# Three engine programs for a pair-product expert layer without loops, and one weight block's low part made earlier

## Chip, cores and metric

One Trainium2 chip, one of its cores. The metric is the device time of one launch in microseconds. The kernel before has a median of 757.08 us over three runs.

## The reference

Three stages follow each other: banded attention, a layer of eight experts of which each token takes one, and a layer of four experts that all tokens take. The change is in the last one, for 1,536 tokens of width 512 and a hidden width of 1,024:

```python
def _moe2_ref(x, domain_probs, w1, w2):
    p = domain_probs / (domain_probs.sum(-1, keepdims=True) + 1e-09)
    out = np.zeros((N, D), dtype=np.float32)
    for e in range(E):                      # E = 4
        h = np.maximum(x @ w1[e], 0.0)
        out += p[:, e:e + 1] * (h @ w2[e])
    return out
```

## The kernel before

Each expert is cut into two halves of its hidden width (`m` is the expert, `half` the half), and each half into two steps `b` of six token tiles. A step on TensorE (PE) is a first product (`later_products`, 84 matmuls at line 2576) and then a second product (`later_outputs`, 126 matmuls at line 2623). Both products are built of seven block products each, named P1 to P7, over sums and differences of 2x2 blocks (Strassen's scheme in Winograd's form). The weight operands of the second product are the blocks and sums called "left" (two blocks, for P1 and P2), T3 (P7), T2 (P6), T1 (P5), T4 (P4) and B22 (P3). P1, P7, P6, P2, P5, P4, P3 is their order on PE.

Every operand is held as a high part and a low part, so each block product is 18 matmuls for three token tiles: high times high, high times low weights (`w2l`, `t2r` or `t3r`), and low (`slot_lo`) times high weights. ScalarE (ACT) makes the high parts of the weights (`second_high`, line 1280, into `w2h`), VectorE (DVE) their low parts (`second_low`, line 1975), and GpSimd (POOL) makes the sums behind T3, T1 and T4 (lines 998, 1000, 1002) and most low parts of the hidden layer (line 982). These weight parts are made once for each half, in its step b = 0. In step b = 1 the same engines prepare the first product's weights of the next half. VectorE also reads each finished tile of the second product out of PSUM into `X` (`read`, line 2034).

What is made in which order is written out by hand. Each engine runs its own list of instructions, and semaphores order them: `w2_hi` counts the high parts, `w2_lo` the low parts. The tables `SECOND_PART` (for PE) and `count` in `second_low` (for VectorE) say which count belongs to which part. SyncE reloads the raw weights when the last low part of a half is made and the later step's products are through.

The first half of expert 0 has code of its own. Its second half is `later_unit(0, 1)`. After it PE runs a hardware loop over m = 1, 2, 3 (line 2636). ScalarE (line 1385) and VectorE (line 2147) loop over m = 1, 2 and have the last expert written out. Inside a loop the counts that an engine waits for are computed in registers. The halves are called units below: (m, half). There are seven of these later units, (0, 1) to (3, 1).

Of the kernel before, what the change touches and what calls it, by code (L numbers as in the profile page):

```python
# [32 lines left out]
def build(nc, q, k, v, n_global, n_local, w_skip, w_gate, m1_w1, m1_w2, probs, m2_w1, m2_w2, out, t_d, xz_d):  # L33
# [8 lines left out]
    E2 = m2_w1.shape[0]  # L42
# [18 lines left out]
    with ctx:  # L61
# [486 lines left out]
        LOW = {"P1": 1, "P6": 2, "P5": 3, "P4": 4, "P3": 5}  # L548
        FIRST_HIGH = {"P1": 1, "P2": 1, "P6": 2, "P4": 2, "P7": 3, "P3": 4, "P5": 5}
        FIRST_LOW = {"P1": 1, "P2": 1, "P6": 2, "P4": 2, "P7": 3, "P5": 4, "P3": 5}  # L550
        SECOND_PART = {"P7": 1, "P1": 2, "P2": 2, "P6": 3, "P5": 4, "P4": 5, "P3": 6}
        SUM_BANK = (2, 6, 7)
        SIDE_BANK = (3, 4, 5)

# [462 lines left out]
        def _(act):  # L1017
# [137 lines left out]
            for b in range(1, NBL):  # L1155
                kind, e, half = blocks[b]
# [105 lines left out]
            def second_high(m, half, name):  # L1262
                if name == "T3":
                    act.wait_ge(t_made, pool_sums(m, half, 1))
                    here, from_ = w2h[:, 4, :, :], t3f
                elif name == "left":
                    act.wait_ge(left_ld, by_next(m, half, 16, 16))
                    here, from_ = w2h[:, 0:2, :, :].rearrange("p a k d -> p (a k) d"), raw2[:, :, 0:256]
                elif name == "T2":
                    act.wait_ge(w_sum, by_next(m, half, 4, 1))  # L1270
                    here, from_ = w2h[:, 5, :, :], raw2[:, 0:2, 0:256]
                elif name == "T1":
                    act.wait_ge(t_made, pool_sums(m, half, 2))
                    here, from_ = w2h[:, 3, :, :], raw2[:, 0:2, 256:512]
                elif name == "T4":
                    act.wait_ge(t_made, pool_sums(m, half, 3))
                    here, from_ = w2h[:, 6, :, :], raw2[:, 2:4, 0:256]
                else:
                    here, from_ = w2h[:, 2, :, :], raw2[:, 2:4, 256:512]
                act.activation(here, from_, ACT.Copy).then_inc(w2_hi, 1)  # L1280
# [18 lines left out]
            def later_step(m, half, b, last):  # L1299
                more = b and not last  # L1300
                for f in range(2):
                    wait(act, pool_lo, by_new(m, half, b, 5, 0))
                    act.wait_ge(prod, by_step(m, half, b, 14, 1 + f))
                    act.activation(c11[:, f, :], ps[:, f, 0:HT], ACT.Copy).then_inc(copied, 1)  # L1304
                    if b == 0 and f == 0:
                        second_high(m, half, "T3")
                if b == 0:
                    second_high(m, half, "left")
                elif more:
                    act.wait_ge(prod, by_step(m, half, b, 14, 4))  # L1310
                    first_high(m, half, "left")
                act.wait_ge(added, by_step(m, half, b, 6, 2))
                act.activation(c11, c11, ACT.Relu).then_inc(relus, 1)
                for f in range(2):
                    act.wait_ge(prod, by_step(m, half, b, 14, 5 + f))
                    act.activation(c21[:, f, :], ps[:, f, 0:HT], ACT.Copy).then_inc(copied, 1)
                    if f == 0:
                        if b == 0:
                            second_high(m, half, "T2")
                        act.wait_ge(relus, by_new(m, half, b, 2, 1))  # L1320
                        act.activation(slot_hi[0][:, :, :], c11, ACT.Copy).then_inc(hd_hi, 1)
                for f in range(2):
                    act.wait_ge(prod, by_step(m, half, b, 14, 7 + f))
                    act.activation(c22[:, f, :], ps[:, 4 + f, 0:HT], ACT.Copy).then_inc(copied, 1)
                if b == 0:
                    second_high(m, half, "T1")
                    second_high(m, half, "T4")
                    second_high(m, half, "B22")
                act.wait_ge(s_new, sums(m, half, b, 1))
                act.activation(c22, c22, ACT.Relu).then_inc(relus, 1)  # L1330
                act.wait_ge(relus, by_new(m, half, b, 2, 2))
                act.activation(slot_hi[1][:, :, :], c22, ACT.Copy).then_inc(hd_hi, 1)
                act.wait_ge(s_new, sums(m, half, b, 2))
                act.activation(slot_hi[2][:, :, :], slot_f[2], ACT.Copy).then_inc(hd_hi, 1)
                act.wait_ge(s_new, sums(m, half, b, 3))
                act.activation(slot_hi[3][:, :, :], slot_f[3], ACT.Copy).then_inc(hd_hi, 1)
                act.wait_ge(s_new, sums(m, half, b, 4))
                act.wait_ge(m2y, multiplied(m, half, b, 3))
                act.activation(slot_hi[0][:, :, :], ps[:, 0:2, 0:HT], ACT.Relu).then_inc(hd_hi, 1)
                if more:  # L1340
                    first_high(m, half, "T24")
                act.wait_ge(s_new, sums(m, half, b, 5))
                act.wait_ge(m2y, multiplied(m, half, b, 6))
                act.activation(slot_hi[2][:, :, :], c21, ACT.Copy).then_inc(hd_hi, 1)
                if more:
                    first_high(m, half, "T3")
                act.wait_ge(m2y, multiplied(m, half, b, 9))
                act.activation(slot_hi[3][:, :, :], c11, ACT.Copy).then_inc(hd_hi, 1)
                if more:
                    first_high(m, half, "B22")  # L1350
                    first_high(m, half, "T1")
# [30 lines left out]
            kind_high(1, 2)  # L1382
            first_unit()
            later_unit(0, 1)
            with act.Fori(1, E2 - 1) as m:
                later_unit(m, 0)
                later_unit(m, 1)
            later_unit(E2 - 1, 0)
# [3 lines left out]
        def _(dve):  # L1392
# [212 lines left out]
            with dve.Else():  # L1605
# [24 lines left out]
                with dve.Fori(0, NI) as i:  # L1630
                    at_tile = i * per_tile + head0
                    count = [0]
# [139 lines left out]
            for b in range(1, NBL):  # L1772
                kind, e, half = blocks[b]
# [182 lines left out]
                    dve.scalar_tensor_tensor(X[:, t, :], ps[:, 6 + k % 2, :], p_, X[:, t, :], ALU.mult, ALU.add).then_inc(acc_done, 1)  # L1956

            def second_low(m, half, name):
                count = {"T3": 1, "left": 2, "T2": 3, "T1": 4, "T4": 5, "B22": 6}[name]
                dve.wait_ge(w2_hi, second_part(m, half, count))  # L1960
                if name == "T3":
                    here, from_, high = t3r[:, :, :], t3f, w2h[:, 4, :, :]
                elif name == "left":
                    here, from_ = w2l[:, 0:2, :, :].rearrange("p a k d -> p (a k) d"), raw2[:, :, 0:256]
                    high = w2h[:, 0:2, :, :].rearrange("p a k d -> p (a k) d")
                elif name == "T2":
                    dve.wait_ge(t_made, pool_sums(m, half, 3))
                    here, from_, high = t2r[:, 0:2, 0:256], raw2[:, 0:2, 0:256], w2h[:, 5, :, :]
                elif name == "T1":
                    here, from_, high = t2r[:, 0:2, 256:512], raw2[:, 0:2, 256:512], w2h[:, 3, :, :]  # L1970
                elif name == "T4":
                    here, from_, high = t2r[:, 2:4, 0:256], raw2[:, 2:4, 0:256], w2h[:, 6, :, :]
                else:
                    here, from_, high = w2l[:, 2, :, :], raw2[:, 2:4, 256:512], w2h[:, 2, :, :]
                dve.tensor_tensor(here, from_, high.bitcast(F32), ALU.subtract).then_inc(w2_lo, 1)  # L1975

            def second_t2(m, half):
                dve.wait_ge(t_made, pool_sums(m, half, 2))
                dve.wait_ge(w2_lo, second_part(m, half, 2))
                dve.tensor_tensor(raw2[:, 0:2, 0:256], raw2[:, 2:4, 256:512], raw2[:, 0:2, 256:512], ALU.subtract).then_inc(w_sum, 1)  # L1980
# [37 lines left out]
            def later_step(m, half, b, last):  # L2018
                more = b and not last
# [25 lines left out]
                if b == 0:  # L2045
                    second_low(m, half, "left")
                    second_t2(m, half)
                    second_low(m, half, "T2")
                elif more:
                    first_low(m, half, "left")  # L2050
                    first_sums(m, half, 1)
                    first_sums(m, half, 2)
# [36 lines left out]
                for i in (3, 4, 5):  # L2089
                    for k in range(3):  # L2090
                        read(i, k)
                if b == 0:
                    second_low(m, half, "B22")
                elif more:
                    first_low(m, half, "T24")
                for k in range(3):
                    read(6, k)
# [46 lines left out]
            v_low(2)  # L2144
            first_unit()
            later_unit(0, 1)
            with dve.Fori(1, E2 - 1) as m:
                later_unit(m, 0)
                later_unit(m, 1)
            later_unit(E2 - 1, 0)  # L2150
# [3 lines left out]
        def _(pe):  # L2154
# [255 lines left out]
            for b in range(NBL):  # L2410
                kind, e, half = blocks[b]
# [221 lines left out]
                products(0, 0, b, True)  # L2633
                outputs(0, 0, b, True)
            later_unit(0, 1, True)
            with pe.Fori(1, E2) as m:
                later_unit(m, 0)
                later_unit(m, 1)

# [29 lines left out]
```

## Time and profile before

| | us |
|---|---|
| median of three runs | 757.08 (755.54 to 758.09) |
| the profiled execution | 756.28 |
| its span, first to last instruction | 754.5 |
| PE busy in the span | 727.3 (96%) |
| VectorE busy | 592.2 (78%) |
| ScalarE busy | 384.1 (51%) |
| GpSimd busy | 259.8 (34%) |

The difference of 1.8 us between execution and span lies around the first and the last instruction. PE's mean granted clock is 0.989 of full speed. Times in the sections below are microseconds from the span's start. The later units run from 306.7 us on.

### The profile page before, as it was taken

What the parts mean: (1) busy time and instruction counts of PE and PEld (TensorE: products, weight loads), DVE (VectorE), ACT (ScalarE), POOL (GpSimd) and SP (SyncE); (2) the same over time, 40 slices, a digit from 0 to 9 for tenths busy, and PEclk for the clock granted to TensorE, in tenths of its full rate; (3) what the DMA queues carried; (4) which work ended last, traced back from release to release, by engine and by line L of the source; (5) the groups of instructions that cost most, each with busy time, mean ns of one, the idle gap of its engine ahead of it and who ended that gap; (6) DMA issues with size and microseconds to landing.
All of it is one profiled execution on the core that took longest, in us unless ns stands there. A gap on an engine that the chain in (4) does not pass through costs nothing.

```text
span 754.5 us, 13727 instructions
## 1 busy us (share of the span) xinstructions
PE 727.3 (96%) x4938; PEld 676.2 (90%) x4938; DVE 592.2 (78%) x1154; ACT 384.1 (51%) x634; POOL 259.8 (34%) x220
## 2 busy tenths in 40 slices
PE   8999999999999999999999999999999979999995
PEld 5999997688888988999999999989999979999995
DVE  6767676999899877588897987958879775798954
ACT  4666665689888543525434452442543435164240
POOL 4011000227165400341640642524174051435455
PEclk9999999999999999999999999989999998999999
DMA  9869951799997100100300200110030020001022
GB/s 157 182 180 266 245 165 44 250 386 384 324 305 142 56 1 1 56 1 1 112 1 1 83 30 2 56 59 1 1 113 1 1 84 31 2 0 57 1 84 84
DMA packets 89692, 74.53 MB, mean 99 GB/s; under 512 B 52754, under 2 KB 66068, under 8 KB 89620
## 3 DMA queue, kind: packets, MB, share of 16 engines
q1 hardware_dynamic: 85620, 64.97, 28.7%
q0 software_dynamic: 3456, 8.43, 4.2%
q8 instruction: 49, 0.80, 0.5%
q10 hardware_dynamic: 544, 0.13, 0.1%
q14 instruction: 23, 0.19, 0.1%
HBM read 67.19 MB, written 6.33 MB: 97 GB/s over the span
## 4 chain that ended last, share of the span: by engine, by line
PE 93%; DVE 3%; issue 2%; ACT 1%; POOL 1%; DMA 0%; POOLq 0%; DVEq 0%; SPq 0%
PE ps L2623 28%; PE ps L2576 28%; PE ps L2404 12%; PE ps L2544 4%; PE ps L2510 4%; PE ps L2203 3%; PE ps L2212 3%; PE ps L2228 3%; PE ps L2227 2%; PE ps L2177 2%; PE ps L2246 1%; PE ps L2377 1%; PE ps L2236 1%; DVE w2l L1975 1%; POOL out L987 1%
## 5 line engine op out<-in xcount | busy, mean ns | idle before, releaser
L2576 PE MATMUL ps<-xs,w1s 128*128 128x384 f32 x1176 | 212.0, 340 | 7.6 <-issue 7.6
L2576 PEld LDWEIGHTS ps<-xs,w1s 128*128 128x128 f32 x1176 | 208.1, 192 | 9.0 <-issue 8.9
L982 POOL TENSOR_TENSOR slot_lo<-shared,slot_hi 128x768 fp32r<-128x768 f32 x56 | 107.2, 1915 | 196.4 <-DVE shared L2072 96.3
L2034 DVE SCALAR_TENSOR_TENSOR X<-ps,prn,X 128x256 f32<-128x256 f32 x294 | 128.1, 477 | 24.8 <-PE ps L2623 24.7
L2623 PE MATMUL ps<-w2h,slot_lo 128*128 128x256 f32 x588 | 119.8, 285 | 0.1
L2623 PE MATMUL ps<-w2h,slot_hi 128*128 128x256 f32 x588 | 118.1, 282 | 0.0
L2623 PEld LDWEIGHTS ps<-w2h,slot_lo 128*128 128x128 f32 x588 | 91.3, 191 | 1.7 <-POOL slot_lo L982 1.1
L2623 PEld LDWEIGHTS ps<-w2h,slot_hi 128*128 128x128 f32 x588 | 91.9, 191 | 0.0
L1304 ACT ACTIVATE shared<-ps 128x384 f32<-128x384 f32 x28 | 13.8, 491 | 111.4 <-PE ps L2576 111.3
L1403 DVE TENSOR_TENSOR piece_lo<-ring,piece_hi 128x1024 fp32r<-128x1024 f32 x48 | 56.3, 1218 | 3.0 <-ACT piece_hi L1026 3.0
L2623 PE MATMUL ps<-w2l,slot_hi 128*128 128x256 f32 x252 | 51.5, 286 | 6.6 <-DVE w2l L1975 6.6
L1474 DVE CUSTOM_DVE_ANT_0 area<-ps,shared 128x256 f32<-128x256 f32 (+1 forms) x96 | 34.7, 399 | 24.3 <-PE ps L2203 22.4
L1055 ACT ACTIVATE area<-area,shared 128x256 f32<-128x256 f32 (+1 forms) x96 | 41.6, 482 | 18.2 <-DVE shared L1474 18.2
L2623 PE MATMUL ps<-t2r,slot_hi 128*128 128x256 f32 x252 | 50.7, 283 | 0.0
L1026 ACT ACTIVATE piece_hi<-ring 128x1024 fp32r<-128x1024 f32 x48 | 48.1, 1060 | 0.0
L2623 PEld LDWEIGHTS ps<-w2l,slot_hi 128*128 128x128 f32 x252 | 39.1, 192 | 8.0 <-DVE w2l L1975 8.0
L2623 PEld LDWEIGHTS ps<-t2r,slot_hi 128*128 128x128 f32 x252 | 39.2, 191 | 0.0
L2044 DVE TENSOR_TENSOR shared<-ps,shared 128x384 f32<-128x384 f32 x28 | 15.2, 553 | 28.1 <-PE ps L2576 28.0
L2404 PE MATMUL ps<-piece_hi,xT_r 128*128 128x512 f32 x128 | 36.0, 404 | 0.6 <-ACT xT_r L1141 0.6
L2228 PE MATMUL ps<-X,raw 128*128 128x65 f32 x192 | 35.4, 273 | 0.0
L2404 PE MATMUL ps<-piece_hi,hT_r 128*128 128x512 f32 x128 | 35.1, 397 | 0.0
L907 POOL DMA_INDIRECT area<-ys_d,tok_i x8 | 12.3, 1534 | 59.6 <-DVE tok_i L1566 33.4
(252 smaller groups left out, 1448.8 us busy)
## 6 DMA issues: line engine op xcount, KB each, us to landing
ring<-in_moe_w SPq DMA_DIRECT2D x24, 1024.0 KB, 14.2
raw<-in_moe_w SPq DMA_DIRECT2D x9, 1024.0 KB, 5.1
shared<-in_moe_w SPq DMA_DIRECT2D x8, 1024.0 KB, 14.6
raw<-in_moe_w SPq DMA_DIRECT2D x14, 512.0 KB, 4.0
X<-in_v SPq DMA_DIRECT2D x16, 192.0 KB, 3.3
ys_d<-X SPq DMA_DIRECT2D x8, 384.0 KB, 3.3
X<-in_k SPq DMA_DIRECT2D x14, 192.0 KB, 4.0
shared<-in_q SPq DMA_DIRECT2D x14, 192.0 KB, 4.2
```

Of the source, the lines that this page charges most:

```text
L982: pool.tensor_tensor(slot_lo[j][:, :, :], from_, slot_hi[j][:, :, :].bitcast(F32), ALU.subtract).then_inc(pool_lo, 1)
L1026: act.activation(unit(piece_hi[b % NHI], x), unit(piece_raw[b % NR], x), ACT.Copy).then_inc(p_hi, 1)
L1055: act.activation(part, part, ACT.Exp, bias=nmax[:, u % 3 * 2 + h:u % 3 * 2 + h + 1], scale=-1.0).then_inc(ex_done, 1)
L1403: dve.tensor_tensor(unit(piece_lo[b % NR], x), unit(piece_raw[b % NR], x), unit(piece_hi[b % NHI], x).bitcast(F32), ALU.subtract).then_inc ...
L1474: dve.tensor_tensor_reduce(p_sb[u % 3][:, 2 * h + c0:2 * h + 2, :].rearrange("p a k -> p (a k)"), ps[:, h, c0 * P:2 * P], nbias[:, head, l ...
L2034: dve.scalar_tensor_tensor(X[:, t, d0:d0 + 256], ps[:, bank, c0:c0 + 256], p_, X[:, t, d0:d0 + 256], ALU.mult, ALU.add).then_inc(acc_done, 1)
L2228: mm = pe.matmul(out_, pt_sb[u % 3][:, 2 * h + 1, :], vn[b][:, i, h, :], start=(i == 0), stop=True)
L2404: mm = pe.matmul(ps[:, bank, :], src[xp][:, c0 + c, :], w[wp][:, c, :], start=(x == 0 and c == 0 and not (kind == "B" and half)), stop=(x ...
L2510: mm = pe.matmul(out_, w1s[:, wp, WI[name], c, f * P:(f + 1) * P], xs[:, 3 * b:3 * b + 3, xp, XI[name], c, :], start=(not onto and x == 0 ...
L2544: mm = pe.matmul(ps[:, 6 + k % 2, :], h_, w2s[:, wp, c, :], start=(x == 0 and c == 0), stop=(x == 2 and c == 3))
L2576: mm = pe.matmul(out_, w1s[:, wp, WI[name], c, f * P:(f + 1) * P], xs[:, 3 * b:3 * b + 3, xp, XI[name], c, :], start=(not onto and x == 0 ...
L2623: mm = pe.matmul(out_, h_[:, c, k * P:(k + 1) * P], w_, start=(fresh and x == 0 and c == 0), stop=(x == 2 and c == 1), skip_group_check=no ...
```

## The change

Two things change. The loops over the experts on the three compute engines become Python loops, so that each expert's instructions are written out and every wait has a constant. And block B22 of the second product's weights moves: its high part on ScalarE from behind T4 to behind "left", its low part on VectorE from behind the reads of P4's tiles to a place ahead of T2, which lies within the step's first product. The counts for PE and VectorE follow.

```diff
-        SECOND_PART = {"P7": 1, "P1": 2, "P2": 2, "P6": 3, "P5": 4, "P4": 5, "P3": 6}
+        SECOND_PART = {"P7": 1, "P1": 2, "P2": 2, "P3": 3, "P6": 4, "P5": 5, "P4": 6}
@@ ScalarE, later_step
                 if b == 0:
                     second_high(m, half, "left")
+                    second_high(m, half, "B22")
...
                     second_high(m, half, "T1")
                     second_high(m, half, "T4")
-                    second_high(m, half, "B22")
...
-            with act.Fori(1, E2 - 1) as m:
+            for m in range(1, E2 - 1):
@@ VectorE
-                count = {"T3": 1, "left": 2, "T2": 3, "T1": 4, "T4": 5, "B22": 6}[name]
+                count = {"T3": 1, "left": 2, "B22": 3, "T2": 4, "T1": 5, "T4": 6}[name]
...
                     second_t2(m, half)
+                    second_low(m, half, "B22")
                     second_low(m, half, "T2")
...
-                if b == 0:
-                    second_low(m, half, "B22")
-                elif more:
+                if more:
                     first_low(m, half, "T24")
...
-            with dve.Fori(1, E2 - 1) as m:
+            for m in range(1, E2 - 1):
@@ TensorE
-            with pe.Fori(1, E2) as m:
+            for m in range(1, E2):
```

On PE, at the end of unit (0, 1) and the start of expert 1. `xs` and `w1s` are the first product's operands. Before:

```order
L2623 MATMUL ps<-w2h,slot_lo_103 128x256 x2
L2636 UNCONDITIONAL_BRANCH
L2636 ISA
L2576 MATMUL ps<-xs,w1s 128x384 x12
L2557 ISA
L2576 MATMUL ps<-xs,w1s 128x384 x12
L2559 ISA
L2576 MATMUL ps<-xs,w1s 128x384 x6
L2559 REGISTER_ALU
```

The end of the same loop's body, behind which PE goes back to its start or out of it:

```order
L2623 MATMUL ps<-w2h,slot_lo_103 128x256 x2
L2636 REGISTER_ALU
L2636 COMPARE_AND_BRANCH
L61 UNCONDITIONAL_BRANCH
```

In the changed kernel the register, loop and branch instructions are gone. Between the last matmul of one expert and the first of the next nothing is left, and only the branch at the program's end stays.

On VectorE, step b = 0 of unit (0, 1), from the "left" low part to the end of the step's reads. The rows at L1975 are the low parts. Before:

```order
L1975 TENSOR_TENSOR w2l<-raw_50,w2h 128x1024
L1980 TENSOR_TENSOR raw_50<-raw_50 128x2x256
L1975 TENSOR_TENSOR t2r<-raw_50,w2h 128x2x256
L2056 TENSOR_TENSOR area<-ps,area 128x384 x2
...
L2034 SCALAR_TENSOR_TENSOR X<-ps,prn,X 128x256 x9
L1975 TENSOR_TENSOR w2l<-raw_50,w2h 128x512
L2034 SCALAR_TENSOR_TENSOR X<-ps,prn,X 128x256 x3
```

After:

```order
L1975 TENSOR_TENSOR w2l<-raw_50,w2h 128x1024
L1980 TENSOR_TENSOR raw_50<-raw_50 128x2x256
L1975 TENSOR_TENSOR w2l<-raw_50,w2h 128x512
L1975 TENSOR_TENSOR t2r<-raw_50,w2h 128x2x256
L2057 TENSOR_TENSOR area<-ps,area 128x384 x2
...
L2034 SCALAR_TENSOR_TENSOR X<-ps,prn,X 128x256 x12
```

The low part of B22 (`w2l`, 128x512) now stands between the sum at L1980 and the low part of T2, and the twelve reads that follow T4's low part are unbroken.

## Rows read from the trace of the kernel before

**Rows 1.** The chain that ended last, by engine.
```profile
PE 93%; DVE 3%; issue 2%; ACT 1%; POOL 1%; DMA 0%; POOLq 0%; DVEq 0%; SPq 0%
```

**Rows 2.** Waits of PE: who was waited for, us, times, longest.
```profile
PE ps L2576 <- issue: 7.6, 4, 3.0
PE ps L2623 <- DVE w2l L1975: 6.6, 7, 0.9
```

**Rows 3.** Stretches: length, busy us by engine, PE clock, DMA share, GB/s.
```profile
321.24:337.82 16.58, 15.64 (x128) 15.22 (x127) 14.80 (x28) 3.64 (x5) 7.78 (x4) 1.00 0.00 1
382.02:398.67 16.65, 15.69 (x128) 15.22 (x127) 14.87 (x28) 3.63 (x5) 7.78 (x4) 1.00 0.01 1
413.24:428.31 15.07, 15.07 (x127) 15.07 (x127) 13.36 (x26) 6.25 (x9) 9.10 (x6) 1.00 0.16 51
428.31:442.87 14.56, 14.56 (x86) 14.56 (x86) 12.22 (x18) 9.89 (x17) 6.08 (x4) 1.00 0.26 94
...
489.14:509.77 20.63, 17.86 (x87) 17.36 (x87) 12.19 (x18) 9.88 (x17) 6.37 (x4) 0.83 0.18 67
...
616.87:639.08 22.21, 17.34 (x87) 17.02 (x87) 11.32 (x18) 9.89 (x17) 5.76 (x4) 0.85 0.19 64
```

**Rows 4.** The chain in order of time, at the loop's turns: start, us, what.
```profile
489.14 2.12 issue
...
493.59 0.66 issue
...
616.87 3.01 issue
...
621.37 1.86 issue
```

**Rows 5.** Timeline of PE, second product of unit (1, 1), b = 0.
```profile
451.54 0.40 PE L2623 MATMUL ps<-t2r,slot_hi 128*128 128x256 f32 x2
451.95 0.50 PE L2623 MATMUL ps<-w2h,slot_lo 128*128 128x256 f32 x2
...
455.99 0.40 PE L2623 MATMUL ps<-w2h,slot_hi 128*128 128x256 f32 x2
457.33 0.50 PE L2623 MATMUL ps<-w2l,slot_hi 128*128 128x256 f32 x2 [0.94 <-DVE w2l L1975]
457.67 0.40 PE L2623 MATMUL ps<-w2h,slot_lo 128*128 128x256 f32 x2
```

**Rows 6.** Timeline of VectorE in the same step.
```profile
430.76 1.77 DVE L1975 TENSOR_TENSOR t3r<-small,w2h 128x512 fp32r<-128x512 f32 x1
...
434.70 0.69 DVE L1980 TENSOR_TENSOR raw<-raw 128x512 f32<-128x512 f32 x1
436.80 0.69 DVE L1975 TENSOR_TENSOR t2r<-raw,w2h 128x512 fp32r<-128x512 f32 x1 [1.40 <-POOL raw L1002]
437.71 0.56 DVE L2056 TENSOR_TENSOR area<-ps,area 128x384 f32<-128x384 f32 x1 [0.21 <-PE ps L2576]
438.75 0.56 DVE L2056 TENSOR_TENSOR area<-ps,area 128x384 f32<-128x384 f32 x1 [0.48 <-PE ps L2576]
...
456.59 0.68 DVE L1975 TENSOR_TENSOR w2l<-raw,w2h 128x512 fp32r<-128x512 f32 x1
```

**Rows 7.** Timeline of ScalarE in the same step.
```profile
430.81 1.05 ACT L1280 ACTIVATE w2h<-raw 128x1024 fp32r<-128x1024 f32 x1
433.50 0.85 ACT L1313 ACTIVATE shared<-shared 128x768 f32<-128x768 f32 x1 [1.64 <-DVE shared L2044]
```

**Rows 8.** Timeline of GpSimd in the same step.
```profile
430.29 1.70 POOL L1000 TENSOR_TENSOR raw<-raw 128x512 f32<-128x512 f32 x1 [1.21 <-DMA raw<-in_moe_w]
435.48 1.29 POOL L1002 TENSOR_TENSOR raw<-raw 128x512 f32<-128x512 f32 x1 [3.48 <-DVE raw L1980]
...
454.12 1.85 POOL L982 TENSOR_TENSOR slot_lo<-shared,slot_hi 128x768 fp32r<-128x768 f32 x1
```

**Rows 9.** DMA queue that fetches instructions, whole span: packets, MB, share.
```profile
q8 instruction: 49, 0.80, 0.5%
```

## The prediction

> **What bounds the kernel now.** I read the chain of waits first: 93% of it is PE [rows 1], so the time is PE's own work plus the places where PE stands still. The list of PE's waits names these places, and only two entries in it are over 1.2 us: 7.6 us in four waits on "issue", ahead of matmuls of the first product, and 6.6 us in seven waits on VectorE's `w2l` at line 1975, ahead of the second product [rows 2]. The reader is to see that the change has one part for each entry.
>
> Next I cut the later units into stretches. An undisturbed first product takes 14.56 us and an undisturbed second product (step b = 1) 15.07 us, both with PE busy throughout at the full granted clock [rows 3]. The step b = 0 takes 16.58 or 16.65 us for the same 126 matmuls, and two first products take 20.63 and 22.21 us at a mean clock of 0.83 and 0.85 [rows 3]. These two begin at 489.14 and 616.87 us, where PE's loop turns back from expert 1 to 2 and from 2 to 3. The chain in order of time shows issue gaps of 2.12 and 0.66 us at the first turn and of 3.01 and 1.86 us at the second [rows 4].
>
> **Part 1, PE's loop written out.** The price of a turn is the whole excess of its stretch, not the gaps alone: 20.63 - 14.56 = 6.07 us and 22.21 - 14.56 = 7.65 us, together 13.72 us [rows 3]. Of that 2.78 + 4.87 = 7.65 us are gaps [rows 4]. The other 6.07 us are matmuls at a lower granted clock. The clock was 1.00 in the stretches ahead, PE then stood still, and the mean of the stretch falls to 0.83; at the 1.2 GHz level a matmul takes longer than at the 2.4 GHz one. With no gap there is no reason for the clock to fall, so I take both shares back. The lower bound is the gaps alone, 7.65 us.
>
> The gap itself is PE without instructions. Going back, it needs code that it left some 120 us earlier, and instructions come by DMA in 49 packets on a queue of their own [rows 9]. Entering the loop from straight code, at 367.46 us, shows no such wait, nor does any other border of units: all four issue waits lie at the two turns [rows 2, 4]. Straight code therefore pays nothing for its fetches, and I cost the added instructions at zero. What covers them is PE's own work, 14.56 or 15.07 us per product. If that cover failed, it would show as issue waits at many places.
>
> Does the pause hide something that is late next? At the four borders of later units without a turn everything that a new expert or half needs (weights, sums, VectorE's low parts) is there in time: the first product from 428.31 us on is one of them and takes 14.56 us [rows 3]. So nothing takes the pause's place.
>
> The loops of ScalarE and VectorE turn once each, while PE is in its own gap, so they are worth nothing by themselves. Their register work goes too. The step b = 0 takes 16.58 us where the code is straight and 16.65 us in the loop [rows 3]; four units are in both loops, so this is 4 x 0.07 = 0.3 us.
>
> **Part 2, B22 early.** PE does the first two matmuls of P3 at 455.99 us and the next pair at 457.33 us, 1.34 us later. Its pace is one pair in 0.24 us, so 1.10 us are lost. The pair after comes 0.34 us later instead of 0.24, another 0.10 us [rows 5]. That is 1.20 us for each of seven units, 8.4 us. The bounds are the idle time that the profile books, 6.6 us [rows 2], and the whole difference to step b = 1, 1.51 to 1.58 us for each unit, 11.0 us [rows 3]. I take 8.4, since the rest of the difference is elsewhere: PE also pauses in P5 for a `slot_lo` (0.41 us from 451.54 to 451.95 instead of 0.24 [rows 5]), and there the change does nothing.
>
> What the moved work costs at its new place: on VectorE the low part takes 0.68 us [rows 6]. VectorE idles 1.40 us between the sum at 434.70 and T2's low part at 436.80, since it waits for GpSimd's sum at line 1002 [rows 6]. B22's low part goes into this gap. On ScalarE the high part (another half of the 1.05 us for "left", so some 0.55 us, an estimate from that row) goes into the 1.64 us ahead of 433.50 [rows 7]; in unit (0, 1) that idle time is shorter but still longer than the copy. It then leaves the row of three copies later in the step, which is no loss. No DMA is moved. SyncE waits for the sixth low part, now T4's, but it waits for products of step b = 1 as well, which come later.
>
> One contact is new. VectorE's op that began at 430.76 took 1.77 us, not 0.69, and GpSimd's at 430.29 took 1.70, not 1.29 [rows 6, 8]. They overlap and seem to take turns. B22's low part would now stand beside GpSimd's sum at 435.48 [rows 8]. If GpSimd waits for it, its sum ends some 0.4 us later (1.70 - 1.29), T2's low part starts at 437.2 and ends at 437.9, and the first add at 437.71 comes about 0.2 us late; the second add has 0.48 us of idle time ahead of it and catches up [rows 6]. PE asks for these adds only in P3 of the first product, the last of its seven blocks, at about 428.31 + 6 x 2.08 = 440.8 us. So this contact costs nothing on the path.
>
> The Trainium skill has this as a rule (page "SBUF — State Buffer", section "Who interferes with whom"): a VectorE instruction with two SBUF inputs and a GpSimd instruction that reads SBUF exclude each other, and whoever came first blocks the other. By it every unit would lose the 0.4 us if the wait lay on the path, 7 x 0.4 = 2.8 us. The long rows agree with the rule, but the idle time behind them takes its price up.
>
> What is late next in P3? Its third part needs `slot_lo` from GpSimd, ready at 454.12 + 1.85 = 455.97 us [rows 8]. Without the wait PE asks for it at 455.99 + 0.48 = 456.47 us [rows 5]. The slack is 0.5 us, small but there.
>
> **Sum.** 13.72 + 8.4 + 0.3 = 22.4 us. The profiled execution took 756.28 us, so 733.9. The median of the runs is 0.80 us above it, which gives 734.7. I forecast 734.3, between the two.
>
> **Rivals.**
> - *GpSimd takes the wait's place.* If its last `slot_lo` comes over 0.5 us later, because the early B22 pushes its chain, PE stops at P3's third part and returns up to the 1.20 us in seven units. For it: the slack is small and P5's low part is already late [rows 5]. Against it: between 436.8 and 454 us GpSimd waits several times for results of VectorE and ScalarE that the move doesn't touch, so a delay of 0.4 us there is absorbed. Time 734.3 + 8.4 = 742.7, or about 738 if half comes back. Chance 8%.
> - *Only the gaps go.* The clock stays low for another reason around these borders: 756.3 - 7.65 - 8.4 - 0.3 = 739.9 us, 740.3 on the middle basis. Against it: it is 1.00 at every other border. Chance 4%.
> - *The residue goes too.* Less work for VectorE in the second product also ends the small pauses in P4 and P5, so that b = 0 costs 15.07 us: 734.3 - 7 x (1.58 - 1.20) = 731.6 us. Against it: VectorE's order up to P4 is the same. Chance 5%.
> - *The slower side: straight code starves.* PE would wait at the packets of its code, with a gap like the turns' smallest, 0.66 us, plus as much again for the clock. From 367 us to the end PE takes some 380 us at one packet per 15 to 17 us, so 25 packets and 33 us: 734.3 + 33 = 767. It decides from 17 starved packets on. Against it: the loop is longer than one or two packets, so the same packets are fetched in it now, and none shows a wait. Chance 2%. By the Trainium skill (page "Runtime: NRT & Kernel Launch", section "Instruction fetch mechanics") crossing such a block is mostly hidden, and a taken branch is what stalls; on both the trace agrees, with four issue waits, all at the turns.
> - *The change doesn't do what it says.* The P3 wait stays because the high part of B22 is late and holds VectorE. It would be 742.7 again, and the idle time on both engines speaks against it. Chance 1%.
>
> **How the numbers follow.** The forecast has 80%. It holds the sum with its errors of about 1 us and the spread of the runs shown, 755.5 to 758.1, so 732.5 to 736.5. To hold eight in ten the range reaches down to the residue rival, 731.6, and up to half of the GpSimd rival, 738. A measurement of this kernel tells about 0.3% (2.3 us) from no change. Every case but the starving one, and a stray mishap, is far beyond that: faster 97%, same 1%, slower 2%.
>
> **What would show it.** No issue wait of PE at the two turns, and first products of 14.56 us at a clock of 1.00 in all seven units. No wait on `w2l`, second products of b = 0 at 15.4 us. VectorE's `w2l` (128x512) right behind the sum at line 1980, in the idle time ahead of T2, with GpSimd's line 1002 at up to 1.7 us. A wait of PE on `slot_lo` in P3, a clock under 1.00, or issue waits at regular distances would show the forecast wrong.

## The result, and the profile after

The changed kernel takes 740.09 us (median of four runs, 739.63 to 740.88) against 757.17 us before (median of four runs); the ratio is 0.978 with a 95% interval of 0.976 to 0.980. It is faster by 17.1 us. The forecast was 734.3 us with a range of 731.6 to 738.0, so it missed: the time lies 2.1 us above the range. It happens to be within 0.2 us of what the prediction gave for its rival "only the gaps go", 739.9 or 740.3 us, but the rows below show another mechanism than that rival's. The profiled execution took 739.89 us, its span is 738.1 us. The span fell by 16.4 us where the sum had 22.4.

The chain of waits by engine, which answers to [rows 1], has become less simple:

```profile
PE 82%; DVE 6%; POOL 4%; SPq 2%; issue 2%; ACT 2%; DMA 0%; POOLq 0%; DVEq 0%
```

PE's own share is 82% where it was 93%, and VectorE and GpSimd have come in. PE's list of waits [rows 2] says where. Both entries of before are gone and a new one heads it:

```profile
PE ps L2622 <- POOL slot_lo L982: 3.3, 14, 0.4
PE ps L2202 <- DVE ql L1454: 1.3, 2, 1.2
```

Fourteen waits on GpSimd's `slot_lo`, two in each of the seven units, 3.3 us together. Lines 2575 and 2622 are what 2576 and 2623 were.

The stretches, which answer to [rows 3]: step b = 0 of unit (0, 1), its second product; both products of (1, 1); and the two units that had the loop's turns. Columns are as in [rows 3].

```profile
321.50:337.95 16.45, 15.85 (x128) 15.34 (x127) 15.26 (x28) 4.52 (x6) 7.75 (x4) 1.00 0.01 1
...
427.89:442.45 14.56, 14.56 (x86) 14.56 (x86) 12.41 (x18) 9.36 (x16) 6.83 (x4) 1.00 0.29 95
442.45:458.56 16.11, 15.67 (x128) 15.20 (x127) 14.92 (x28) 4.17 (x6) 7.76 (x4) 1.00 0.00 1
488.19:502.75 14.56, 14.56 (x86) 14.56 (x86) 12.42 (x18) 9.35 (x16) 6.78 (x4) 1.00 0.29 93
502.75:518.86 16.11, 15.69 (x128) 15.22 (x127) 14.92 (x28) 4.18 (x6) 7.77 (x4) 1.00 0.01 2
608.79:623.35 14.56, 14.56 (x86) 14.56 (x86) 12.42 (x18) 9.35 (x16) 6.25 (x4) 1.00 0.29 93
```

The two first products at the former turns take 14.56 us at a clock of 1.00. That is the whole 13.7 us of the loop term, the clock's share with it. The second products of b = 0 take 16.11 us and not 15.4. That is the miss: 0.5 us came back in five of the units, and less than 0.2 in the first and the last, where 1.20 was forecast for each.

The queue that fetches instructions, which answers to [rows 9], has seven packets less than before, so written-out code did not bring more of them:

```profile
q8 instruction: 42, 0.69, 0.4%
```

On PE the pause at P3 is gone, but there are two others, in P6 and P5 (timeline of PE, unit (1, 1), to be read beside [rows 5]):

```profile
446.81 0.40 PE L2622 MATMUL ps<-t2r,slot_hi 128*128 128x256 f32 x2
447.40 0.50 PE L2622 MATMUL ps<-w2h,slot_lo 128*128 128x256 f32 x2 [0.20 <-POOL slot_lo L982]
...
451.55 0.40 PE L2622 MATMUL ps<-t2r,slot_hi 128*128 128x256 f32 x2
452.19 0.50 PE L2622 MATMUL ps<-w2h,slot_lo 128*128 128x256 f32 x2 [0.24 <-POOL slot_lo L982]
```

From one pair to the next it is 0.59 us in P6 and 0.64 in P5, where the pace is 0.24. In P5 it was 0.41 before [rows 5], and in P6 there was no such pause (timeline of PE, kernel before):

```profile
447.22 0.40 PE L2623 MATMUL ps<-t2r,slot_hi 128*128 128x256 f32 x2
447.46 0.40 PE L2623 MATMUL ps<-w2h,slot_lo 128*128 128x256 f32 x2
```

The chain in order of time leads to the P6 pause:

```profile
427.89 10.42 PE ps L2575 x60
438.36 0.33 issue
438.69 1.02 DVE area L2057 x2
439.81 0.96 DVE shared L2060
440.76 0.94 DVE shared L2063 x2
441.73 0.97 DVE area L2065
442.72 0.85 ACT slot_hi L1334
443.60 0.06 DVE slot_lo L2069
443.67 0.81 issue
444.48 0.96 DVE shared L2073
445.44 0.07 issue
445.51 1.85 POOL slot_lo L982
447.40 1.94 PE ps L2622 x14
```

The chain leaves PE in the first product and runs from VectorE's first add at 438.69 us to the operand of P6, with one op of ScalarE at 442.72 and GpSimd's `slot_lo` at its end. VectorE's list is busy from that add up to 445.43 us, without idle time that anything could catch up in. So that first add matters after all. VectorE's and GpSimd's timelines around it, which answer to [rows 6] and [rows 8], show why it is late. VectorE:

```profile
430.29 0.68 DVE L1975 TENSOR_TENSOR t3r<-small,w2h 128x512 fp32r<-128x512 f32 x1
...
433.95 0.69 DVE L1980 TENSOR_TENSOR raw<-raw 128x512 f32<-128x512 f32 x1
434.56 0.68 DVE L1975 TENSOR_TENSOR w2l<-raw,w2h 128x512 fp32r<-128x512 f32 x1
436.50 2.26 DVE L1975 TENSOR_TENSOR t2r<-raw,w2h 128x512 fp32r<-128x512 f32 x1 [1.26 <-POOL raw L1002]
438.69 1.01 DVE L2057 TENSOR_TENSOR area<-ps,area 128x384 f32<-128x384 f32 x2
```

GpSimd:

```profile
434.72 1.68 POOL L1002 TENSOR_TENSOR raw<-raw 128x512 f32<-128x512 f32 x1 [2.59 <-DVE raw L1980]
436.37 1.84 POOL L982 TENSOR_TENSOR slot_lo<-shared,slot_hi 128x768 fp32r<-128x768 f32 x1
```

B22's low part is in the idle time, as forecast, and GpSimd's sum beside it takes 1.68 us instead of 1.29, as forecast. T2's low part takes 2.26 us instead of 0.69. GpSimd's next op, its low part for P1, started at 436.37 us, ahead of VectorE's at 436.50, and ran to 438.21. In the kernel before, GpSimd's op came 0.08 us after VectorE's at 436.80 [rows 6] (timeline of GpSimd, kernel before):

```profile
436.88 2.32 POOL L982 TENSOR_TENSOR slot_lo<-shared,slot_hi 128x768 fp32r<-128x768 f32 x1
```

The two have changed places, and the first add came 10.8 us into the step (438.69 - 427.89) instead of 9.4 (437.71 - 428.31).

GpSimd's low part for P1 needs two things: its own sum at line 1002 to be done, and the high part of the same operand from ScalarE (`slot_hi`). ScalarE's rows, the kernel before and then the changed one:

```profile
435.97 0.83 ACT L1321 ACTIVATE slot_hi<-shared 128x768 fp32r<-128x768 f32 x1
435.22 0.83 ACT L1322 ACTIVATE slot_hi<-shared 128x768 fp32r<-128x768 f32 x1
```

Before, `slot_hi` was ready at 436.80 us, 0.03 us after GpSimd's sum had ended (436.77), and GpSimd had to wait for it while VectorE started. Now it is ready at 436.05 us and the longer sum ends at 436.40, so GpSimd goes straight on.

### The profile page after: what moved, and what is told of

Same layout as the page of the kernel before. It is cut to its first block, busy times and chain, and to the rows that moved or that the text cites. A ratio compares the mean times of both kernels' runs of the same rounds, so it can differ in the third digit from the quotient of the medians.

```text
span 738.1 us, 12836 instructions
## 1 busy us (share of the span) xinstructions
PE 721.7 (98%) x4938; PEld 671.4 (91%) x4938; DVE 597.6 (81%) x1154; ACT 384.3 (52%) x634; POOL 260.2 (35%) x220
## 4 chain that ended last, share of the span: by engine, by line
PE 82%; DVE 6%; POOL 4%; SPq 2%; issue 2%; ACT 2%; DMA 0%; POOLq 0%; DVEq 0%
PE ps L2575 24%; PE ps L2622 22%; PE ps L2403 12%; PE ps L2543 4%; PE ps L2509 4%; POOL slot_lo L982 4%; PE ps L2202 3%; PE ps L2211 3%; PE ps L2227 3%; PE ps L2226 2%; PE ps L2176 2%; PE ps L2245 1%; DVE area L2057 1%; PE ps L2376 1%; DVE area L2065 1%
## 5 line engine op out<-in xcount | busy, mean ns | idle before, releaser
L2575 PE MATMUL ps<-xs,w1s 128*128 128x384 f32 x1176 | 206.2, 334 | 0.0
L2575 PEld LDWEIGHTS ps<-xs,w1s 128*128 128x128 f32 x1176 | 203.5, 188 | 0.1
L982 POOL TENSOR_TENSOR slot_lo<-shared,slot_hi 128x768 fp32r<-128x768 f32 x56 | 103.7, 1852 | 196.3 <-DVE shared L2073 105.1
L1474 DVE CUSTOM_DVE_ANT_0 area<-ps,shared 128x256 f32<-128x256 f32 (+1 forms) x96 | 34.7, 399 | 24.3 <-PE ps L2202 22.4
L1975 DVE TENSOR_TENSOR t2r<-raw,w2h 128x512 fp32r<-128x512 f32 x21 | 30.9, 1471 | 8.8 <-POOL raw L1002 8.8
L881 POOL CAST kh<-kh 128x480 fp32r<-128x480 f32 (+2 forms) x9 | 4.9, 543 | 80.9 <-DVE kl L1449 80.9
## 6 DMA issues: line engine op xcount, KB each, us to landing
shared<-in_moe_w SPq DMA_DIRECT2D x8, 1024.0 KB, 14.6
```

The costliest lines, as they stand in the source:

```text
L982: pool.tensor_tensor(slot_lo[j][:, :, :], from_, slot_hi[j][:, :, :].bitcast(F32), ALU.subtract).then_inc(pool_lo, 1)
L1474: dve.tensor_tensor_reduce(p_sb[u % 3][:, 2 * h + c0:2 * h + 2, :].rearrange("p a k -> p (a k)"), ps[:, h, c0 * P:2 * P], nbias[:, head, l ...
L2575: mm = pe.matmul(out_, w1s[:, wp, WI[name], c, f * P:(f + 1) * P], xs[:, 3 * b:3 * b + 3, xp, XI[name], c, :], start=(not onto and x == 0 ...
```

## The experiments

My theory after this: the loop term was right, and the B22 term lost most of its value since GpSimd now comes first. The rivals: the written-out code costs something elsewhere; the extra 0.68 us on VectorE is itself the delay; the order of the two ops is off the path.

### Each half of the change alone

**Loops written out, B22 late** (`loops_only`):

```diff
-            with act.Fori(1, E2 - 1) as m:
+            for m in range(1, E2 - 1):
-            with dve.Fori(1, E2 - 1) as m:
+            for m in range(1, E2 - 1):
-            with pe.Fori(1, E2) as m:
+            for m in range(1, E2):
```

> The kernel before with the three loops written out and nothing else; B22's low part stays behind the reads of P4. Theory (the loop term of the prediction was right, and the B22 term was mis-sized): 757.2 - 13.7 - 0.3 = 743.2 us, all seven units with the 1.2 us pause at P3, no issue wait, a granted clock of 1.00. Rival (the two parts give each other something, for instance the turn's pause had hidden DMA or VectorE work that is now late): over 744.5 us, with a stretch of a first product over 14.6 us.

Measured: 744.76 us, 0.984 of the kernel before (0.980 to 0.988). The total is 1.6 us over the theory's and just past the 744.5 from which I had counted the rival. The four runs are 743.7, 743.8, 745.7 and 745.9 us, and the profiled one is 743.68. But the rival's own mark, a first product over 14.6 us, isn't there: every first product is at its undisturbed length. One of the seven units shows something else:

```profile
382.72:399.29 16.57, 15.63 (x128) 15.24 (x127) 14.79 (x28) 3.64 (x5) 7.78 (x4) 1.00 0.00 1
...
443.49:460.83 17.34, 15.92 (x128) 15.28 (x127) 15.56 (x29) 4.24 (x6) 7.76 (x4) 1.00 0.00 1
490.47:505.03 14.56, 14.56 (x86) 14.56 (x86) 11.17 (x18) 9.89 (x17) 6.83 (x4) 1.00 0.31 97
612.00:626.56 14.56, 14.56 (x86) 14.56 (x86) 11.17 (x18) 9.89 (x17) 6.75 (x4) 1.00 0.27 92
```

Six second products of b = 0 take 16.57 us, one takes 17.34. In that one unit GpSimd came first without any change to B22. Its timeline and then VectorE's:

```profile
436.07 1.29 POOL L1002 TENSOR_TENSOR raw<-raw 128x512 f32<-128x512 f32 x1 [3.49 <-DVE raw L1980]
437.47 1.85 POOL L982 TENSOR_TENSOR slot_lo<-shared,slot_hi 128x768 fp32r<-128x768 f32 x1
```

```profile
437.82 2.05 DVE L1975 TENSOR_TENSOR t2r<-raw,w2h 128x512 fp32r<-128x512 f32 x1 [1.83 <-POOL raw L1002]
```

So the order of the two is a race that the kernel before won by 0.08 us. Losing it costs 0.77 us in that unit (17.34 - 16.57). That unit explains part of the excess. The later units also begin 0.7 us later than in the kernel before (307.38 against 306.66 us), and 756.28 - 13.7 - 0.3 + 0.8 + 0.7 = 743.8 us is the profiled run. Why two of the runs are 2 us slower still is open, since there is no trace of them.

**B22 moved, loops kept** (`b22_only`): the change without the three hunks above.

> The changed kernel with its three loops put back, so that only B22's two parts are moved. Theory: no wait on w2l at P3, but steps b = 0 of some 16.1 us (16.45 where the code is straight) with pauses at P6 and P5 for slot_lo, 0.5 us less than before for each unit: 757.2 - 3.5 = 753.7 us. Rival (the move is worth its 8.4 us and the loss in the changed kernel comes from the written-out code): 748.8 us.

Measured: 754.98 us, 0.997 (0.994 to 0.999). By the ratio that is 2.4 us faster, by the medians beside it (756.74) 1.8, where the theory had 3.5. It is 1.3 us over the theory's 753.7 and 6.2 over the rival's 748.8. The turns are there (issue waits of 10.3 us in this execution) and so are the new pauses, in twelve waits:

```profile
PE ps L2575 <- issue: 10.3, 4, 3.6
PE ps L2622 <- POOL slot_lo L982: 3.6, 12, 0.4
```

### Which loop it was

**Only TensorE's loop written out** (`pe_only`), and **only the other two** (`act_dve_only`); the edits are the third line pair of the diff above, and the first two.

> The kernel before with only TensorE's loop written out; ScalarE and VectorE keep theirs, and B22 is late. Theory (the turns cost time only on PE): as with all three loops out, 744.8 us, plus at most 0.3 us for the register work in the loops, 744 to 745.5. Rival (the turns of ScalarE and VectorE were hidden by PE's pause and now show): a pause of PE of 1 to 4 us in the first product of expert 2, so 746 to 749 us.

> The kernel before with the loops of ScalarE and VectorE written out and TensorE's kept. Theory: PE's two turns stay with their gaps and the lower clock, so 756.7 us less 0.3 at most. Rival (PE's long turns come in part from the other engines' turns at the same time): 750 to 754 us.

Measured: 743.39 us, 0.982 (0.979 to 0.985), and 757.51 us, 1.001 (0.999 to 1.003). The first is 0.6 us below the range that I had given (744 to 745.5); it has no unit in which GpSimd comes first, and `loops_only`, from which I had taken the 744.8, has one. The loop term is PE's. With only PE written out no pause of ScalarE or VectorE shows at their turn. The first products at the former turns:

```profile
489.92:504.48 14.56, 14.56 (x87) 14.56 (x86) 12.17 (x18) 9.88 (x17) 5.71 (x4) 1.00 0.30 97
611.58:626.14 14.56, 14.56 (x87) 14.56 (x86) 12.10 (x18) 9.88 (x17) 6.06 (x4) 1.00 0.29 94
```

Here too the instruction queue q8 has 42 packets instead of 49. The register work of the other two loops, which I had put at 0.3 us, is too small to see in the times, but the stretches have it: b = 0 takes 16.62 to 16.65 us in the four units inside the loops of `pe_only`, and 16.57 in the other three and in six units of `loops_only`.

### Who comes first

**GpSimd held until T2's low part is done** (`t2_first`), on top of the changed kernel, at `low_part(n, "P1", c11)` in GpSimd's program:

```diff
+                if b == 0:
+                    pool.wait_ge(w2_lo, second_part(u // 2, u % 2, 4))
                 low_part(n, "P1", c11)
```

> The changed kernel in which GpSimd, in step b = 0, starts its low part for P1 only when VectorE has made T2's low part. No work is added. Theory (in the changed kernel GpSimd's op comes first and holds VectorE up for some 1.5 us, and this delay runs through VectorE's chain to the pauses at P6 and P5): T2's low part takes 0.7 us, the first add starts at about 9.9 us into the step instead of 10.8, the pause at P6 goes and that at P5 falls to what it was, b = 0 takes 15.45 us instead of 16.1, and the time is 740.1 - 7 x 0.65 = 735.5 us. Rival (the 0.68 us of extra work on VectorE in this place is itself the delay, whoever comes first): 739 to 740.5 us.

Measured: 735.29 us, 0.971 (0.968 to 0.974), where the theory had 735.5 and the rival at least 739. One wait more and no work less brings 4.8 us. VectorE has the same work at the same place, in this order:

```profile
433.66 0.69 DVE L1977 TENSOR_TENSOR w2l<-raw,w2h 128x512 fp32r<-128x512 f32 x1
435.60 0.69 DVE L1977 TENSOR_TENSOR t2r<-raw,w2h 128x512 fp32r<-128x512 f32 x1 [1.26 <-POOL raw L1002]
436.45 0.56 DVE L2059 TENSOR_TENSOR area<-ps,area 128x384 f32<-128x384 f32 x1 [0.16 <-PE ps L2577]
```

T2's low part takes 0.69 us, the first add waits for PE again, and b = 0 takes 15.36 or 15.37 us in six units (15.60 in unit (0, 1)), what the prediction had for the change itself:

```profile
441.55:456.91 15.36, 15.36 (x127) 15.17 (x127) 14.17 (x27) 3.63 (x5) 7.75 (x4) 1.00 0.00 1
```

**The bad order without the move** (`pool_first`), on top of `loops_only`, in VectorE's `later_step`:

```diff
                     second_t2(m, half)
+                    dve.wait_ge(pool_lo, lo_count(m, half, b, "P1"))
                     second_low(m, half, "T2")
```

> The loops written out, B22 late as before, and T2's low part on VectorE made to wait until GpSimd's low part for P1 is done, so the order that the changed kernel shows, without moving B22. Theory: VectorE is about 1.3 us later at the adds, so the pauses at P6 and P5 appear here too (0.35 and 0.4 us instead of none and 0.17), beside P3's: b = 0 about 17.1 us instead of 16.6 and the time 743.2 + 7 x 0.5 = 746.7 us. Rival (the order of these two ops is off the path, the move's loss lies elsewhere): within 0.7 us of the kernel with the loops written out alone, 743.2.

Measured: 748.53 us, 0.988 (0.985 to 0.992). That is 1.8 us over the 746.7 expected. It is 3.8 us slower than `loops_only` by the medians and 4.8 by the profiled runs (748.51 and 743.68), where 3.5 was expected: b = 0 takes 17.2 to 17.3 us in six units and 17.61 in unit (0, 1), so I had the price for each unit too low. The pauses for `slot_lo` stand beside the old one for `w2l`:

```profile
PE ps L2624 <- DVE w2l L1975: 6.6, 7, 0.9
PE ps L2624 <- POOL slot_lo L982: 3.0, 12, 0.4
```

So a late T2 makes the new pauses even with B22 where it was, and with B22 early only one in P5 is left when T2 is on time (0.34 us from pair to pair in `t2_first`, 0.41 in the kernel before). The 0.68 us of the early B22 is not the delay. The early B22 acts by the order of the other two.

**T2's low part behind the adds** (`t2_behind_adds`), on top of the changed kernel, with no wait added:

```diff
                     second_low(m, half, "B22")
-                    second_low(m, half, "T2")
                 for f in range(2):
...
                     dve.tensor_tensor(c22[:, f, :], ps[:, f, 0:HT], c22[:, f, :], ALU.add).then_inc(added, 1)
+                if b == 0:
+                    second_low(m, half, "T2")
```

> The changed kernel with T2's low part on VectorE moved behind the two adds at line 2057, and no new wait. The adds read one operand from PSUM and need not share anything with GpSimd. Theory: VectorE's chain behind the adds carries T2's low part, 0.6 us, instead of the 1.2 us or so that the changed kernel loses; the pause at P6 goes, that at P5 is 0.4 us, b = 0 takes some 15.7 us, the time 740.1 - 7 x 0.4 = 737.3 us. Rival (any delay on VectorE at this place costs PE the same): 739.5 to 740.5 us.

Measured: 737.51 us, 0.974 (0.971 to 0.976), with b = 0 at 15.76 us, 0.2 us and 0.1 us over what was expected. GpSimd still goes first here, and the adds at 436.74 us, which read one operand from PSUM, take their 0.56 us beside its low part, which runs to 437.60.

This gives a scale. VectorE's sum that follows on the adds (line 2060 in the changed kernel) starts 11.18 us into the step in `t2_first`, 11.58 here and 11.92 in the changed kernel, and b = 0 takes 15.36, 15.76 and 16.11 us. What VectorE loses at this place, PE loses in full. Units (0, 1) and (3, 1) of the changed kernel fit the same line: the sum starts 12.25 and 12.23 us into the step there, and b = 0 takes 16.45 and 16.41 us.

### The rest

**T1's low part later too** (`t1_later`), on top of `t2_first`, in VectorE's `later_step`:

```diff
                     read(1, 0)
-                    second_low(m, half, "T1")
                 dve.wait_ge(relus, by_new(m, half, b, 2, 2))
                 dve.scalar_tensor_tensor(c21, c21, 0.0, c22, ALU.max, ALU.add).then_inc(s_new, 1)
+                if b == 0:
+                    second_low(m, half, "T1")
```

> The changed kernel with GpSimd's low part for P1 held until T2's low part is done, and on VectorE T1's low part moved behind the sum at line 2083 on which the operand of P5 rests. Theory (what is left of the step b = 0, 15.36 us against 15.07, is VectorE's chain to P5, on which T1's 0.68 us stand): P5's slot_lo comes 0.6 us earlier, b = 0 takes 15.07 us, the time is 735.3 - 7 x 0.29 = 733.3 us. Rival (the rest is GpSimd's own row of three ops, or T1's low part is late for P5): 735 to 736 us.

Measured: 733.66 us, 0.968 (0.966 to 0.971), where 733.3 was expected. It beats both kernels, and it is the fastest of this study; `t2_first` has 0.971 (0.968 to 0.974) against its own runs of the kernel before. The stretches say what the total leaves close: b = 0 takes 15.07 us (15.09 in the last unit) and not 15.36. The chain of one step b = 0 is PE and nothing else:

```profile
427.17 14.56 PE ps L2578 x84
441.74 15.07 PE ps L2625 x126
```

All fourteen steps of the later units now have PE at its undisturbed pace.

## Why the prediction was wrong, point by point

- **What bounds the kernel** was read rightly. PE's two waits were real and both went.
- **The price of the loop's turns**, 13.72 us, was right. The stretches at the turns fell from 20.63 and 22.21 us to 14.56 each, and taking the clock's share as well as the gaps was right: `pe_only` and `loops_only` have it whole. That straight code pays nothing for its fetches was right too, and the starving rival is excluded: no issue wait of PE is left on its list, and the instruction queue has 42 packets, not 49. The rival "only the gaps go" gave 739.9 us, nearly the measured time. That is a coincidence: by it the first products at the turns would be slow, and they run at a clock of 1.00 in 14.56 us.
- **The register work**, 0.3 us, can't be told from the totals; the stretches of `pe_only` and `loops_only` bear it out (16.62 to 16.65 against 16.57 us in four units).
- **The gain at P3**, 7 x 1.20 = 8.4 us, is the step that failed as a net value. The pause went in every unit, so the gross figure stands. But b = 0 went from 16.58 to 16.45 us in unit (0, 1) and to 16.41 in (3, 1), and from 16.56 to 16.65 us down to 16.09 to 16.12 in the other five. Over the seven units that is 2.9 us, of which 0.3 is the register work, so some 2.6 us came back, not 8.4. With 2.6 in place of 8.4 the sum gives 734.3 + 5.8 = 740.1 us, which is the time measured.
- **The contact with GpSimd** is where it failed. I wrote that T2's low part would start 0.4 us late and end at 437.9 us, and that the second add's idle time takes this up. The start was placed well: it came 0.12 us later in the step than before (8.61 against 8.49 us). The end was not: 10.87 us into the step instead of some 9.6. Two things were wrong. The first is that I looked at the op beside B22 and not at the next one in GpSimd's list. The low part for P1 stood 0.08 us behind T2's low part (436.88 against 436.80). The sum's 0.4 us of delay let the input from ScalarE get ready meanwhile, so that GpSimd went on without a pause. T2's low part waits for the same sum by a semaphore and came 0.13 us too late. The price is 1.6 us in T2's low part (2.26 - 0.69), beside the 0.4 I took, which was for the sum alone.
- The second is **who waits for the adds**. I asked when PE needs the adds themselves, 440.8 us, and found slack, since the second add ends at 439.3 us [rows 6]. The next to wait is VectorE's own list: behind the adds stands the chain shown above, with no idle time to catch up in, and at its end the operand of P6; that of P5 follows. `t2_behind_adds` shows the exchange: what VectorE is late there, PE is late (0.40 us and 0.40 us).
- **The Trainium skill's rule** on VectorE and GpSimd ("SBUF — State Buffer", section "Who interferes with whom") was weighed for the wrong pair. For the pair T2 and P1 it gives what the trace shows: the later one is held until the other ends, at 438.21 us, and then runs some 0.6 us, to 438.76. In `t2_first`, where the two are kept apart, T2's low part takes 0.69 us.
- **The rival that came true** is nearest to "GpSimd takes the wait's place". It had 738 us with half of the gain at P3 lost and 742.7 with all of it; some two thirds are lost. GpSimd's `slot_lo` is what PE waits for, as there. But I put it at P3, where there is still no wait, and argued that a delay of 0.4 us before 454 us is absorbed. It sits in P6 and P5, and what makes it late is VectorE's list. With 8% this was weighed too low.

## What to carry to other kernels

Where an op is put into idle time that ends with a semaphore, ask what both engines do next at its end. If the next op of each wants the same resource, a shift of a few tenths of a microsecond can change their order (the lead was 0.08 us here), and the price is most of an op (1.6 us of GpSimd's 1.84). And the slack of a result is not the time until its reader on another engine wants it: what stands behind it in its own engine's list may have none. A long loop on the engine that sets the time costs at each turn a gap without instructions and then a slower clock; here it was 6.1 and 7.7 us, and on the engines with time to spare nothing that the totals show (ratio 1.001, 0.999 to 1.003). That the gap is the fetch of code is argued, from the seven packets that go with the loop; no run tests it by itself.

## What was not expected of the hardware

The order of the two ops can be lost in a single unit of a program that wins it in the others. In `loops_only` VectorE's op came 0.46 us after GpSimd's sum had ended (437.82 against 437.36 us) where it comes within 0.03 us in the kernel before (436.80 against 436.77) and 0.10 in the changed kernel (436.50 against 436.40). One packet of an instruction queue lies in the microseconds around it (queue, packets, MB, share, from 436 to 439 us):

```profile
q14 instruction: 1, 0.01, 0.6%
```

In narrower stretches this packet shows only after 438.6 us, when VectorE's op had been running since 437.82. So it does not explain the late start. `act_dve_only` has the same in the same unit, (1, 1): VectorE's op at 437.57 us, 0.46 us after the sum had ended (437.11), and a b = 0 of 17.06 us. These are the two kernels that have VectorE's loop written out and B22 late, and nothing else held back; `pe_only`, which keeps that loop, has no such unit. So the place in VectorE's code seems to matter, and by what means stays open.

The time of the work ahead of the later units also differed, though its code is the same: it ended at 306.66 us in the profiled execution before, at 306.96 in that after, and between 307.37 and 308.62 in those of the other eight kernels. The 0.3 us explain why the span fell by 16.4 us where the stretches give 13.7, 2.6 and 0.3. Differences of a microsecond between two kernels are therefore read from the stretches here and not from the totals.
